# One pooled-attention and mixer kernel: two thirds of each tile's probabilities transposed by VectorE and SBUF-to-SBUF transfers

### What is the reference?

```python
q_pool = q.reshape(B, H, S // 2, 2, D).mean(axis=3)          # (4, 8, 576, 64)
scores = np.matmul(q_pool, k.transpose(0, 1, 3, 2)) / sqrt(D)  # (4, 8, 576, 1152)
attn = np.exp(scores - scores.max(-1, keepdims=True))
attn = attn / (attn.sum(-1, keepdims=True) + 1e-9)
x = matmul(attn, v)  ->  (B, 576, 512)
u = x + ((x.transpose(0, 2, 1) @ U @ V).transpose(0, 2, 1))
out = u + np.maximum(u @ w_ch1, 0) @ w_ch2
```

### What does the change do?

Keys 0 to 767 of each tile (six of nine key tiles, `LATE_KTS`) are no longer transposed by TensorE. VectorE transposes them within 32x32 blocks into `stage`, and SyncE issues 16 transfers for each window that carry block row a, block column c of `stage` to partitions 32c of `pT`, slot a: 32 transfers and 3.54 MB for each pair (128 partitions x 6 key tiles x 1152 queries x 4 bytes). Keys 768 to 1151 go by TensorE and one ScalarE copy as before. The score banks become two sets of two banks for the first two thirds, and one bank for the last third; VectorE reduces the two banks in one instruction, and ScalarE's two exps exchange their sizes. In `values` the key tiles 6, 7, 8 come first; window 1 gets two more small matmuls for each key tile, for the slot of tile 8, which holds 32-query blocks in another order. Window 0 now ends in the next pair, and window 1 a few tiles later than before. Keys and queries are laid out twice in DRAM, so that one transfer of 128 partitions takes the place of two of 64; they are loaded two pairs ahead, after the window-0 transfers. The last matrix V of the mixer is loaded into k_raw[0] after all transfers, and was loaded at the start before.

```diff
+            SLOTS = (4, 5)
+            SLOT = [0, 2, 1, 3, 0, 3, 1, 4, 2]
+            LATE = 2
+            LATE_KTS = 3 * LATE
...
-            pT = sb("pT", [P, NKT, 2 * SQ])
+            pT = [sb(f"pT{w}", [P, NKT, 4, SLOTS[w], BLOCK]) for w in range(2)]
+            stage = [sb(f"stage{w}", [P, LATE_KTS, 4, SLOTS[w], BLOCK]) for w in range(2)]
             oT = sb("oT", [P, SQ + HALF])
-            v_ab_raw = sb("v_ab_raw", [P, 2 * SQ])
+            v_ab_raw = k_raw[0]
...
-            ps_head = [trio[0][:, 0, 0:C3], solo[1][:, 0:C3]]
-            ps_tail = trio[0][:, 1:3, 0:C3]
-            ps_probs, ps_out = trio[1], solo[0]
+            ps_late = [trio[n][:, 0:2, 0:C3] for n in range(2)]
+            ps_early, ps_probs = trio[0][:, 2:3, 0:C3], trio[1][:, 2:3, 0:C3]
+            ps_turn, ps_out = solo[1], solo[0]
...
-            WINDOWS = [(0, 2 * P), (2 * P, SQ)]
-            SPLITS = [(0, 2), (2, 4), (4, 6), (6, 9)]
+            ORDER = [*range(LATE_KTS, NKT), *range(LATE_KTS)]
+            PIECES = [(0, 1), (1, 3), (3, 6), (6, 9)]
+            EARLY_DONE = 1
+            W0_AT = {7: 0, 8: 1}
+            W0_AFTER = {0: 2, 1: 3}
+            W1_AT = {2: 0, 3: 1, 4: 2, 5: 3}
+            COPY_AT = {2: 0, 6: 1}
+            TURN_AT = 6
...
+                def move(i, p, w):
+
+                    if w == 0 and not (isinstance(i, int) and i == 0):
+                        sp.wait_ge(out_full, 2 * i - 1)
+                    sp.wait_ge(staged, NQT * i + (4, NQT)[w])
+                    for a in range(4):
+                        for c in range(4):
+                            sp.dma_start(pT[w][c * BLOCK:(c + 1) * BLOCK, 0:LATE_KTS, a, :, :]
+                                         .rearrange("p k s n -> p k (s n)"),
+                                         stage[w][a * BLOCK:(a + 1) * BLOCK, :, c, :, :]
+                                         .rearrange("p k s n -> p k (s n)")).then_inc(moved[w][p], 16)
...
                 def pair(m, p, first, last):
                     i = 2 * m + p
-                    if not last:
-                        for x in range(2):
-                            sp.wait_ge(k_cut[x], i + 1)
-                            load_k(x, i + 1)
-                            sp.wait_ge(q_added[x], i + 1)
-                            load_q(x, i + 1)
-                    if first:
-                        sp.dma_start(u_ab[:, :, :, :], moe_U).then_inc(uv_in, 16)
-                        sp.dma_start(v_ab_raw[:, :], moe_V).then_inc(uv_in, 16)
+                    if not first:
+                        move(i - 1, 1 - p, 1)
+                    move(i, p, 0)
                     if not last:
                         if not first:
                             sp.wait_ge(out_full, 2 * i)
                         for x in range(2):
                             load_v(x, i + 1, 1 - p)
+                    if not (isinstance(i, int) and i >= PAIRS - 2):
+                        for x in range(2):
+                            sp.wait_ge(k_cut[x], i + 2)
+                            load_k(x, i + 2)
+                            sp.wait_ge(q_added[x], i + 2)
+                            load_q(x, i + 2)
...
+                sp.wait_ge(out_full, 2 * PAIRS - 2)
+                move(PAIRS - 1, 1, 1)
+                sp.wait_ge(k_cut[0], PAIRS)
+                sp.dma_start(v_ab_raw[:, :], moe_V).then_inc(v_ab_in, 16)
+                sp.wait_ge(u_in, 16)
...
-                    pe.wait_ge(probs_late if c == 0 else probs_early, n + 1)
+                    pe.wait_ge(probs_early, n + 1)
                     if not (first and t == 0):
                         pe.wait_ge(pT_done[c], n)
-                    if c == 0 and t == 6 and not first:
-                        pe.wait_ge(x_ready, i)
                     for m in range(3):
                         kt = 3 * c + m
-                        mm = pe.transpose(ps_probs[:, c, m * P:(m + 1) * P], probs[t % 3][:, kt * P:(kt + 1) * P],
-                                          ident[:, :])
+                        mm = pe.transpose(ps_probs[:, c - LATE, m * P:(m + 1) * P],
+                                          probs[t % 3][:, kt * P:(kt + 1) * P], ident[:, :])
                     mm.then_inc(probs_turned, 1)
...
-                    lo, hi = WINDOWS[w]
-                    if split[0] == 0:
+                    lo, hi = PIECES[piece]
+                    if piece == 0:
                         for x in range(2):
                             pe.wait_ge(v_in[x][p], 16 * (m + 1))
-                        for c in range(3):
-                            pe.wait_ge(pT_done[c], tiles(i, 4 if w == 0 else NQT))
-                    for kt in range(*split):
+                        for c in range(LATE, 3):
+                            pe.wait_ge(pT_done[c], tiles(i, (4, NQT)[w]))
+                    for n in range(lo, hi):
+                        kt = ORDER[n]
+                        if kt == 0:
+                            pe.wait_ge(moved[w][p], 256 * (m + 1))
                         for x in range(2):
-                            mm = pe.matmul(ps_out[x * D:(x + 1) * D, 0:hi - lo], v_keys[x][p][:, kt, :],
-                                           pT[:, kt, x * SQ + lo:x * SQ + hi], start=(kt == 0), stop=(kt == NKT - 1))
-                    if split[1] == NKT:
+                            s = (2, 3)[w] * x
+                            mm = pe.matmul(ps_out[x * D:(x + 1) * D, 0:2 * P].rearrange("p (a n) -> p a n", a=4),
+                                           v_keys[x][p][:, kt, :],
+                                           pT[w][:, kt, :, s:s + 2, :].rearrange("p a s n -> p a (s n)"),
+                                           start=(n == 0), stop=(n == NKT - 1))
+                        for x in range(2) if w == 1 else ():
+                            mm = pe.matmul(ps_out[x * D:(x + 1) * D, 2 * P:2 * P + HALF]
+                                           .rearrange("p (a n) -> p a n", a=2), v_keys[x][p][:, kt, :],
+                                           pT[w][:, kt, 2 * x:2 * x + 2, 2, :], start=False, stop=(n == NKT - 1),
+                                           skip_group_check=True)
+                    if piece == EARLY_DONE:
+                        mm.then_inc(early_used, 1)
+                    if hi == NKT:
                         mm.then_inc(out_full, 1)
...
-                        for c in (1, 2):
+                        for c in range(LATE, 3):
                             turn_probs(i, t, c, first)
-                        if t == 5 and not first:
-                            pe.wait_ge(pT_done[0], tiles(i, t))
+                        if t in W0_AFTER and not first:
+                            values(m - 1 + p, 1 - p, 0, W0_AFTER[t])
+                        if t in W1_AT and not first:
+                            if W1_AT[t] == 0:
+                                pe.wait_ge(out_copied, 2 * i - 1)
+                            values(m - 1 + p, 1 - p, 1, W1_AT[t])
+                        if t == TURN_AT and not first:
+                            turn_out(i - 1)
+                        if t == TURN_AT + 1 and not first:
                             turn_halves(i - 1)
-                        turn_probs(i, t, 0, first)
-                        if t < 4 and not first:
-                            if t == 0:
-                                pe.wait_ge(out_copied, 2 * i - 1)
-                            values(m - 1 + p, 1 - p, 1, SPLITS[t])
-                        if t == 4 and not first:
-                            turn_out(i - 1)
-                        if t == 5 and not first:
-                            pe.wait_ge(x_whole, i)
-                        if t > 4:
-                            values(m, p, 0, SPLITS[t - 5])
+                        if t in W0_AT:
+                            if W0_AT[t] == 0 and not first:
+                                pe.wait_ge(out_copied, 2 * i)
+                            values(m, p, 0, W0_AT[t])
...
+                pe.wait_ge(u_in, 16)
+                pe.wait_ge(probs_late, NQT * PAIRS)
+                for t in range(0, 3):
+                    mix_low(pe, 0, t)
+                for piece in W0_AFTER.values():
+                    values(PAIRS // 2 - 1, 1, 0, piece)
+                for t in range(3, 5):
                     mix_low(pe, 0, t)
                 pe.wait_ge(out_copied, 2 * PAIRS - 1)
-                values(PAIRS // 2 - 1, 1, 1, (0, NKT))
-                for t in range(2, 4):
+                for piece in range(EARLY_DONE + 1):
+                    values(PAIRS // 2 - 1, 1, 1, piece)
+                for t in range(5, NQT):
                     mix_low(pe, 0, t)
+                for piece in range(EARLY_DONE + 1, len(PIECES)):
+                    values(PAIRS // 2 - 1, 1, 1, piece)
                 turn_out(PAIRS - 1)
...
-                        act.wait_ge(probs_turned, 3 * n - 6)
+                        act.wait_ge(probs_turned, (3 - LATE) * (n - 2))
```

(151 more changed lines are left out.)

13 lines of the change are left out of this document (7 added, 6 removed).

### Where does the old version spend its time?

One profiled execution on the slowest core, in us unless ns is written; L12 is line 12 of the kernel. 1 busy time (PEld: TensorE's weight loads), 2 busy tenths in 40 slices (PEclk: granted clock), 3 DMA queues, 4 the chain that ended last, 5 costly groups with the idle time before them and its releaser, 6 DMA issues. The chain is left out here.

```text
span 978.4 us, 16303 instructions
## 1 busy us (share of the span) xinstructions
PE 948.9 (97%) x5696; PEld 778.1 (80%) x5696; DVE 454.5 (46%) x975; ACT 427.1 (44%) x1039; POOL 343.5 (35%) x209
## 2 busy tenths in 40 slices
PE   3899999999999999999999999999999999999998
PEld 3677777777777777777776588999999999989997
DVE  4676667676666666666664442121221221221211
ACT  3766666666666666666665243111111121121110
POOL 4758545854586448645900274000000000000000
PEclk9999999999999999999999999999999999999999
DMA  9531453144413441344000540000000000000101
GB/s 225 163 96 36 114 122 98 44 99 121 107 47 88 121 116 44 81 121 120 26 1 1 201 143 1 19 15 1 33 1 1 32 0 0 32 0 0 33 1 33
DMA packets 24194, 61.95 MB, mean 63 GB/s; under 512 B 3168, under 2 KB 7264, under 8 KB 24160
## 3 DMA queue, kind: packets, MB, share of 16 engines
q1 hardware_dynamic: 24160, 61.49, 23.7%
HBM read 56.75 MB, written 4.72 MB: 63 GB/s over the span
## 5 line engine op out<-in xcount | busy, mean ns | idle before, releaser
L443 DVE TENSOR_REDUCE part_max<-trio 128x1 f32<-128x384 f32 x360 | 183.3, 551 | 76.5 <-PE trio L289 71.0
L403 ACT ACTIVATE pT<-trio 128x384 f32<-128x384 f32 x288 | 125.8, 488 | 168.9 <-PE trio L303 168.7
L768 DVE SCALAR_TENSOR_TENSOR hT<-trio,hT 128x384 fp32r<-128x384 f32 x96 | 53.5, 557 | 274.4 <-ACT hT L712 274.4
L712 ACT ACTIVATE hT<-trio 128x384 fp32r<-128x384 f32 x96 | 47.3, 492 | 306.2 <-PE trio L614 306.2
L625 PE MATMUL trio<-w_hi,hT 128*128 128x512 f32 x576 | 179.1, 392 | 0.0
L303 PE MATMUL trio<-ident,probs 128*128 128x128 f32 x1296 | 168.3, 273 | 0.2 <-ACT probs L391 0.2
L318 PE MATMUL solo<-pT,v_keysA 128*64 128x256 f32 (+1 forms) x576 | 166.4, 417 | 0.0
L318 PE MATMUL solo<-pT,v_keysB 128*64 128x256 f32 (+1 forms) x576 | 166.4, 417 | 0.0
L303 PEld LDWEIGHTS trio<-ident,probs 128*128 128x128 f32 x1296 | 151.8, 142 | 5.3 <-ACT probs L391 0.6
L614 PE MATMUL trio<-uT_hi,w_hi 128*128 128x384 f32 x384 | 131.0, 341 | 0.0
L391 ACT ACTIVATE probs<-trio,neg_max 128x768 f32<-128x768 f32 x144 | 130.0, 903 | 1.1 <-DVE neg_max L446 1.0
(11 more groups left out here) (88 smaller groups left out, 1327.7 us busy)
## 6 DMA issues: line engine op xcount, KB each, us to landing
q_rawA<-in_q_dram SPq DMA_DIRECT2D x32, 288.0 KB, 6.1
k_rawA<-in_k_dram SPq DMA_DIRECT2D x32, 288.0 KB, 5.0
q_rawB<-in_q_dram SPq DMA_DIRECT2D x32, 288.0 KB, 8.5
k_rawB<-in_k_dram SPq DMA_DIRECT2D x32, 288.0 KB, 7.3
w_raw<-in_moe_w_ch_dram SPq DMA_DIRECT2D x16, 512.0 KB, 10.4
v_keysA<-in_v_dram SPq DMA_DIRECT2D x16, 288.0 KB, 2.8
v_keysB<-in_v_dram SPq DMA_DIRECT2D x16, 288.0 KB, 3.2
out_dram<-X SPq DMA_DIRECT2D x16, 256.0 KB, 2.0
```

The lines of the kernel that those rows point to most:

```text
L403: nc.scalar.activation(to, from_, ACT.Copy).then_inc(pT_done[c], 1)
L443: nc.vector.tensor_reduce(part_max[:, t, c:c + 1], chunk_bank(p, t, c), AX_X, ALU.max).then_inc(max_part, 1)
L712: nc.scalar.activation(hT[:, 0, f % 2, :], ps_h[:, f % 2, 0:C3], ACT.Relu).then_inc(h_hi, 1)
L768: nc.vector.scalar_tensor_tensor(out=hT[:, 1, f % 2, :], in0=ps_h[:, f % 2, 0:C3], scalar=0.0, in1=hT[:, 0, f % 2, :].bitcast(F32), op0=AL ...
```

### How long did it take before?

| | |
|---|---|
| median of 3 runs | 980.54 us (980.18 to 980.61) |
| the profiled execution: its own time / its span | 980.32 us / 978.4 us |
| TensorE matmul busy | 948.9 us (97%), 5696 instructions |
| VectorE busy | 454.5 us (46%), 975 instructions |
| ScalarE busy | 427.1 us (44%), 1039 instructions |
| GpSimd busy | 343.5 us (35%), 209 instructions |
| DMA | 61.95 MB, 24194 packets, mean 63 GB/s |

### What was expected?

TensorE was taken to set the attention's pace, with VectorE and transfers close behind. A pair of 28.6 us saves 3.7 us, 59 us over 16 pairs; 980.5 - 59 + 5 = 926 us, range 893 to 968 us.

### Did it help?

The edit saved 3.9% of the run time.

The kernel with the change takes 941.52 us (median of 4 runs, 940.48 to 943.53), against 980.52 us before on the same chips: a ratio of 0.9605, 95% interval 0.9589 to 0.9622, 39 us less. The profiled execution has a span of 938.7 us.

What follows compares the result with a forecast made beforehand.

Steps and rivals of the forecast that it cites:

- TensorE would need 27.4 us for a pair, instead of 32.3: Attention, TensorE: 6.4 us of transposes saved and 1.5 us of small matmuls added leave 27.4 us for each pair.
- Six transposes: TensorE in each attention tile: nine stand 1.07 us, 0.119 us each; six in nine tiles save 6.4 us a pair.
- The small matmuls for the last tile: Window 1 on TensorE: 18 for each pair in two instructions each, 36 at 0.04 us, adding an estimated 1.5 us.
- VectorE would come close behind: Attention, VectorE: 2.6 us a tile, with waits about 2.85, or 26.5 us for a pair with the normalising.
- The transfers of a pair would fill 27 us and cost small waits: SyncE's queue: transfers 15 us plus loads up to 12 us; small TensorE waits make a pair 28.6 us.
- one rate of 235 GB/s: Rate of loads with full DMA engines, at which the 3.54 MB of a pair were to take 15 us.
- 5 us would come back at the end: End of the attention: the mixer's V is loaded and cut only behind the last transfers, costing about 5 us.
- Slower, at about 1040 us: Short 512 and 640 byte runs between 32 partitions at 150 GB/s: transfers take 36 us a pair; slower's chance 0.12.

### Why was the prediction right, and which term was too small?

The main cause: TensorE was full in the attention and lost work. Six of nine transposes gone from each tile are 0.66 us less, 95 us over 144 tiles. The kernel became 39 us faster, not 95. The largest part of the difference, 41.6 us, is lost because the transposed blocks now arrive by 32 small transfers for each pair of heads, too late for TensorE. With the same bytes in 8 wide transfers for each pair (placed without regard to where the blocks belong) the kernel took 899.9 us; with the three remaining transposes repeated until there were nine again, 973.7 us. So the work taken away is worth 73.8 us when the transfers land in time, and 32.2 us as the change was built. Nearly all of the 21 us between 73.8 and 95 are short waits of TensorE that nine transposes filled: with the wide transfers, neighbouring score matmuls stand 1.25 us further apart in sum for each pair, 20 us over 16. The rest of the 39 us, 7 us, is there even with nine transposes: TensorE is then busy for 100 of 100 us, where it was for 98.8 before.

The forecast was 926 us. Its steps, one by one:

- **TensorE would need 27.4 us for a pair, instead of 32.3.** The size held, by luck: without late transfers a pair took 27.2 us, but three errors cancelled in the sum. Six transposes are worth 5.9 us, not 6.4, since three in a row stand 0.41 us before the next matmul and nine 1.07. The small matmuls for the last tile, put at 1.5 us, cost about nothing: 0.21 us for 256 columns and 0.06 for 64 make the 0.27 us that 320 columns took before. That would leave 26.4 us. Most of the other 0.8 us are short waits for score banks, which the sum did not have: the steps between score matmuls take 11.1 us of a pair, and took 10.5 before.
- **VectorE would come close behind, with 0.95 us each for reducing and for turning 768 columns.** Held: 946 and 971 ns. VectorE isn't what lifts the pair to 29.4 us: with a sixth of the bytes in each transfer a pair took 27.6 us at the same work of VectorE, and TensorE waited no longer for the exps (14.5 us up to 500 us, against 14.1). Neither VectorE nor ScalarE is free of cost, though: those waits are for an exp of ScalarE, which itself waits for VectorE's row maximum.
- **The transfers of a pair would fill 27 us and cost small waits, for a pair of 28.6 us.** This is the step that was mis-sized. A pair takes 29.4 us (452.46 - 99.42 us between the V loads of twelve pairs), so late transfers cost 2.2 us over the 27.2, where 1.2 were forecast. The 0.8 us that this is over the forecast pair are 13 us over 16 pairs, of the 15.5 us by which the time lies over 926. The step divided all bytes by one rate of 235 GB/s, and no single rate held: loads and window 1's transfers together moved at 391 and then at 201 to 243 GB/s with the DMA engines full, and window 0's alone at 150 GB/s with the engines 0.65 busy. What makes window 1 late is a sum. SyncE needs 0.6 us for a transfer of 20, 64, 96 or 120 KB alike, 9.8 us for a window of 16. The loads of keys and queries stand right ahead in the queue, and the transfers then land a median of 6.0 us after their issue, instead of 2.4. In one pair window 1 needed 16.9 us in all. Any one part made smaller removes TensorE's waits for transfers from 120 to 459 us: a sixth of the bytes at the same number gave 917.9 us and a pair of 27.6 us, a quarter of the number (and wide) at the same bytes 899.9 us and 27.2 us, half of the loads issued earlier 925.2 us and 28.3 us. (In the last one the waits for the exps grew to 20.1 us; why is open.) In the run of 917.9 us the transfers of the first two pairs were whole, and 13.5 of its 18 us over the 899.9 fall before the fifth load of V. 24 wide transfers for each window at the same bytes gave 1042.3 us, with the queue without a gap. Another order of the narrow transfers gave 940.4 us, no change. What the width of 32 partitions adds at an equal number is open.
- **The clock was not in the sum.** Four times the granted clock fell to 0.50, that is from 2.4 to 1.2 GHz. Three of these times came with waits for transfers of 8.3, 3.9 and 2.3 us, but after waits of 2.9 and 2.5 us it stayed at 1.00. TensorE worked about 3.5 us at half the clock each time, 6.9 us lost in all. With the waits for transfers of 27.4 us that is 34 of the 41.6 us between 941.5 and 899.9 us. TensorE's waits for the exps were 5 us longer as well (14.1 against 8.9 us).
- **5 us would come back at the end, behind the late load of the mixer's V.** The size held, but not the reason. From the last scores to SyncE's first load of the MLP's weights the kernel took 19.3 us before and 24.8 after, 5.5 more. GpSimd's cut of V (until 505.7 us) and TensorE's last products with their normalising (505.7 us) ended together. In the run of four wide transfers a window, V was cut at 460.4 us, and the load of the weights still began only at 465.7 us, 23.7 us after the last scores. More of the product with V simply stands behind the last scores. That an earlier load of V would gain something was not tried.
- **Slower, at about 1040 us, if the transfers went at only 150 GB/s, filled 36 us and paced the pair.** (36 us are 3.7 us over the old 32.3 and not 3.5, which makes 1040 us without the 5 at the end.) The 150 GB/s were there, in window 0, but not the 36 us, since the loads and window 1's transfers moved faster. The pair was paced by its transfers only when their number went to 24 a window: 35.1 us a pair and 1042.3 us. That was the number and not the short runs of bytes, which the run of 899.9 us had too.

The doubled banks, which the prediction left out of its sum, are a condition of the whole: with one set, exp and scores of neighbouring tiles became one chain of 40.7 us a pair, and the kernel took 1121.8 us.

The Trainium skill ("DMA: Bandwidth & Descriptors", Rules for kernel authors) advises to coalesce many small transfers into one large one. The runs with 8 and with 48 transfers of 128 partitions for each pair, 899.9 and 1042.3 us at the same bytes, agree.

### What carries over to other kernels?

Where blocks are carried by DMA inside a pipelined stage, count the transfers as well as the bytes: at 0.6 us each on one queue, 16 for a window are 10 us before the last is issued, and what stands ahead of them in the queue makes them land later still. Give the consumer that distance in tiles, and put loads that aren't urgent behind the transfers that are, or far ahead of them. A wait on TensorE can cost more than its length: with three of the waits here it worked about 3.5 us at half the clock, which is 1.7 us lost each time. Before taking work from a full engine, find out what the next chain would be, as with the banks here.

### What did the runs show of the hardware?

- A transfer from SBUF to SBUF, issued by SyncE, took 0.59 to 0.61 us of its queue (medians) whether it carried 20, 64 to 80, or 96 to 120 KB; one of 384 or 480 KB took 0.78 us. From issue to landing the small ones needed 1.8 to 2.6 us (medians), and 6.0 us where they stood behind loads on full DMA engines.
- VectorE turned 128x768 float32 values in 32x32 blocks in 969 ns, about what it took to reduce as many from PSUM (946 ns).
- TensorE's granted clock fell in some stretches with waits and not in others. Behind a wait of 3.9 us that ended at 120 us it stood at 0.50 for about three microseconds (0.83 over the ten), but it was 1.00 in the ten microseconds that follow a wait of 2.9 us at 328 us. The Trainium skill ("TensorE: Matmul & The Clock Gate", HAM oscillation) describes a matmul loop that starts at the lower clock each time it has waited for a transfer. Here that held behind the wait of 3.9 us, and not behind that of 2.9 us.
